# Down products of the second batch's experts by Strassen's scheme, with split weights kept in DRAM

**Trace summary.** The page is one execution under the profiler, slowest core; times in us unless marked ns, Lnnn a source line. Parts: engine busy times, 40 slices in busy tenths (PEclk is TensorE's granted clock), DMA queues, the critical chain, the costliest instruction groups (busy, mean ns, idle before and its releaser), DMA issues.

```text
span 1335.0 us, 21848 instructions
## 1 busy us (share of the span) xinstructions
PE 1324.9 (99%) x7902; PEld 1219.3 (91%) x7902; DVE 796.0 (60%) x1463; ACT 610.1 (46%) x1300; POOL 324.8 (24%) x370
## 2 busy tenths in 40 slices
PE   8999999999999999999999999999999999999998
PEld 7899999999889898999989898989899998989896
DVE  8877587577676464646455457646464645545452
ACT  7974454354526262525344354526252534435250
POOL 6654031405030213213030404030321304040200
PEclk9999999999999999999999999999999999999999
DMA  9723122212121222212131313222221212131211
GB/s 329 242 92 112 33 72 72 79 48 80 48 80 48 80 70 72 80 56 80 55 95 32 95 48 93 82 82 69 72 79 57 80 54 95 32 95 48 63 33 64
DMA packets 53018, 106.72 MB, mean 80 GB/s; under 512 B 5808, under 2 KB 15024, under 8 KB 52912
## 3 DMA queue, kind: packets, MB, share of 16 engines
q1 hardware_dynamic: 52912, 105.29, 25.4%
HBM read 102.12 MB, written 3.15 MB: 79 GB/s over the span
## 4 chain that ended last, share of the span: by engine, by line
PE 98%; DVE 1%; DMA 0%; issue 0%; POOL 0%; ACT 0%; SPq 0%; DVEq 0%; ACTq 0%; POOLq 0%
PE bank L674 43%; PE bank L737 39%; PE bank L734 10%; PE bank L593 2%; PE bank L576 2%; PE bank L560 1%; PE bank L602 0%; DMA k_sb<-kw 0%; PE bank L764 0%; POOL bias L468 0%; DVE prob L1225 0%; PE bank L787 0%; ACT hid_h L997 0%; DVE hid_l L1375 0%; PE bank L663 0%
## 5 line engine op out<-in xcount | busy, mean ns | idle before, releaser
L674 PE MATMUL bank<-xc_h,up_h 128*128 128x384 f32 x1120 | 375.6, 335 | 0.1
L674 PE MATMUL bank<-xc_h,up_l 128*128 128x384 f32 x1120 | 375.0, 335 | 0.0
L674 PE MATMUL bank<-xc_l,up_h 128*128 128x384 f32 x1120 | 374.8, 335 | 0.0
L737 PE MATMUL bank<-down_h,hid_l 128*128 128x512 f32 x768 | 299.7, 390 | 0.0
L737 PE MATMUL bank<-down_l,hid_h 128*128 128x512 f32 x768 | 299.6, 390 | 0.0
L737 PE MATMUL bank<-down_h,hid_h 128*128 128x512 f32 x768 | 299.4, 390 | 0.0
L484 POOL TENSOR_TENSOR up_raw<-up_raw 128x256 f32<-128x256 f32 x80 | 69.3, 866 | 892.4 <-DMA up_raw<-w_up 757.4
L1333 DVE TENSOR_TENSOR up_l<-up_raw,up_h 128x512 fp32r<-128x512 f32 (+1 forms) x234 | 202.8, 899 | 53.1 <-ACT up_h L930 52.0
L674 PEld LDWEIGHTS bank<-xc_h,up_h 128*128 128x128 f32 x1120 | 210.3, 188 | 4.2 <-issue 1.0
L674 PEld LDWEIGHTS bank<-xc_l,up_h 128*128 128x128 f32 x1120 | 210.2, 188 | 2.7
L674 PEld LDWEIGHTS bank<-xc_h,up_l 128*128 128x128 f32 x1120 | 210.3, 188 | 0.0
(11 more groups left out here) (130 smaller groups left out, 1445.7 us busy)
## 6 DMA issues: line engine op xcount, KB each, us to landing
up_raw<-w_up SPq DMA_DIRECT2D x80, 512.0 KB, 3.6
down_raw<-w_down SPq DMA_DIRECT2D x160, 256.0 KB, 2.7
v_sb<-vw SPq DMA_DIRECT2D x44, 256.0 KB, 4.7
k_sb<-kw SPq DMA_DIRECT2D x12, 288.0 KB, 7.1
q_sb<-qT SPq DMA_DIRECT2D x12, 256.0 KB, 5.7
out<-x_sb SPq DMA_DIRECT2D x11, 256.0 KB, 2.7
out<-x_sb SPq DMA_DIRECT2D x2, 128.0 KB, 2.8
nraw<-sizes SPq DMA_DIRECT2D x1, 2.0 KB, 2.8
```

Source lines behind the costliest of these rows:

```text
L674: mm = nc.tensor.matmul(ps[:, 0:HALF], a[quad % UP_BUFS][:, w, k, :], b[x][:, k, :], start=(n == 0 and not add), stop=(n == 5), skip_group ...
L737: mm = nc.tensor.matmul(ps[:], x[a][:, t // 3, t % 3 * P:t % 3 * P + P], w[b], start=start, stop=stop)
```

**Starting point.**

| | before |
|---|---|
| median of three runs | 1337.34 us (1337.31 to 1337.44) |
| span of the profiled execution | 1335.0 us |
| PE busy | 1324.9 us (99%) |
| DVE busy | 796.0 us (60%) |
| ACT busy | 610.1 us (46%) |
| POOL busy | 324.8 us (24%) |
| DMA, mean over the span | 106.72 MB, 80 GB/s |
| chain that ended last | PE 98%, DVE 1% |
| of it, up products (L674) | 43% |
| of it, down products of experts (L737) | 39% |

**Computes.**

```python
# N, D, E, F = 1536, 512, 8, 1024, all float32
logits = x @ w_gate
P = np.exp(logits - logits.max())
for _ in range(8):
    P /= P.sum(1, keepdims=True) + 1e-09
    P /= P.sum(0, keepdims=True) + 1e-09
    P *= N / E
for e in range(E):
    h = np.maximum(x @ w1[e], 0.0)
    ye = h @ w2[e]
    out += P[:, e:e + 1] * ye
```

**Patch.** In the expert steps of batch 0 (`GATE` to `FAST` - 1, computed as before) the split up weights of every quad (high and low of all seven operands, 1,792 KB) are saved to DRAM, and so are the split down weights: four sums of quarters of the down weights are formed by GpSimd for each pair of tiles and split, and three of the raw quarters' splits and the four sums' make 1,792 KB a pair. In the expert steps of batch 1 nothing is loaded raw: each quad loads 1,792 KB of split up weights, and each of the seven down products loads 1,024 KB of split down weights, into three buffers each. There the hidden features are multiplied by the gate before the down product (`share`, the gate's rows broadcast to all partitions), their sums are formed by GpSimd, and the down product is made by Strassen's scheme: seven products in two halves, 14 groups of 4 tiles x 3 multiplications of 384 columns, outputs on partitions, each added by VectorE to `totals`. In the last step the seven totals are joined, turned by TensorE (24 transposes of 128x128), copied and stored.

```diff
@@ names and places @@
+        up_kept = nc.dram_tensor("up_kept", [E * FP, P, 2 * SLOTS * 2 * P], F32)
+        down_kept = nc.dram_tensor("down_kept", [E, P, FT // 2, 2, 7 * 2 * P], F32)
...
+        FAST = blocks.index((1, HALVES))
+        FAST_QUAD = FP * FAST
+        FIRST_KEPT = FP * GATE
+        FIRST_TILE = FT * GATE
+        PAIRS_KEPT = (FAST - GATE) * FT // 2
+        ORDER = ("P1", "P5", "P3", "P7", "P6", "P2", "P4")
+        O11, T1, O22, T3, T2, O21, T4 = range(7)
...
@@ SyncE: what the first batch saves, what the second loads @@
+                def save_up(quad):
+                    sp.dma_start(up_kept[quad - FIRST_KEPT], up_hl[quad % UP_BUFS][:].rearrange("p c s k f -> p (c s k f)").bitcast(F32)).then_inc(up_saved[quad % UP_BUFS], 16)
+                def save_pair(s, p):
+                    e, buf = s - GATE, 2 * p % DOWN_BUFS
+                    sp.wait_ge(down_ready, s * FT + 2 * p + 2)
+                    sp.dma_start(down_kept[e, :, p, :, 0:2 * P], down_hl[:, :, buf, 0:2 * P].bitcast(F32)).then_inc(pair_saved[p % 2], 16)
+                    sp.dma_start(down_kept[e, :, p, :, 2 * P:6 * P], down_hl[:, :, buf + 1, :].bitcast(F32)).then_inc(pair_saved[p % 2], 16)
+                def save_sums(s, p):
+                    sp.wait_ge(dsum_ready, FT // 2 * (s - GATE) + p + 1)
+                    sp.dma_start(down_kept[s - GATE, :, p, :, 6 * P:14 * P], dsum_hl[:].rearrange("p c s d -> p c (s d)").bitcast(F32)).then_inc(dsum_saved, 16)
+                def load_fast_up(quad):
...
+                def load_fast_w(m):
+                    e, k = divmod(m, 7)
+                    if e < E:
+                        if m < 3:
+                            sp.wait_ge(up_ready, len(PIECES) * FAST_QUAD)
+                            sp.wait_ge(down_ready, FT * FAST)
+                            sp.wait_ge(down_summed, 4 * PAIRS_KEPT)
+                            sp.wait_ge(dsum_ready, PAIRS_KEPT)
+                        else:
+                            sp.wait_ge(group_done, 2 * (m - 2))
+                        for n in range(2):
+                            sp.wait_ge(pair_saved[n], 32 * (2 * e + 2))
+                        sp.wait_ge(dsum_saved, 16 * (FT // 2 * e + 4) if m != 2 else 16 * PAIRS_KEPT)
+                        slot = RECIPE[ORDER[k]][0]
+                        sp.dma_start(fast_w[m % 3][:].rearrange("p f c d -> p (f c) d").bitcast(F32), down_kept[e, :, :, :, slot * 2 * P:(slot + 1) * 2 * P]
+                                     .rearrange("p f c d -> p (f c) d")).then_inc(fast_w_in[m % 3], 16)
...
+                    next_down(tile + 2)
+                    next_down(tile + 3)
+                    if keep:
+                        save_pair(s, 0)
+                        save_sums(s, 0)
+                    next_down(tile + 4)
                     if s == 0:
                         next_up(quad + 5)
...
+                for s in range(FAST, STEPS):
+                    e, quad = s - FAST, s * FP
+                    load_share(e + 1)
+                    for i in range(FP):
+                        load_fast_up(quad + UP_BUFS + i)
+                    for k in range(7):
+                        load_fast_w(7 * e + 3 + k)
...
@@ GpSimd @@
+                def sum_down(s, p):
+                    tile, pair = s * FT + 2 * p, FT // 2 * (s - GATE) + p
+                    even, odd = down_raw[:, 0, :], down_raw[:, 1, :]
+                    s4, s1, s2, s3 = [dsum[:, n, :] for n in range(4)]
+                    pool.wait_ge(down_in[0], 16 * (tile // RAWS) + 16)
+                    pool.wait_ge(down_in[1], 16 * (tile // RAWS) + 16)
+                    pool.wait_ge(dsum_ready, pair)
+                    nc.gpsimd.tensor_tensor(s1, even[:, 2 * P:DM], odd[:, 2 * P:DM], ALU.add).then_inc(down_summed, 1)
+                    nc.gpsimd.tensor_tensor(s3, even[:, 0:2 * P], even[:, 2 * P:DM], ALU.subtract).then_inc(down_summed, 1)
+                    pool.wait_ge(down_summed, 4 * pair + 2)
+                    nc.gpsimd.tensor_tensor(s2, s1, even[:, 0:2 * P], ALU.subtract).then_inc(down_summed, 1)
+                    pool.wait_ge(down_summed, 4 * pair + 3)
+                    nc.gpsimd.tensor_tensor(s4, odd[:, 0:2 * P], s2, ALU.subtract).then_inc(down_summed, 1)
+                def mix_hidden(n):
+                    i = n % FP
+                    x = [hid_g[:, k, i, :] for k in range(7)]
+                    x12 = parts[:, C12, :]
+                    pool.wait_ge(scaled, 4 * n + 2)
+                    nc.gpsimd.tensor_tensor(x[T1], x12, x[O11], ALU.subtract).then_inc(mixed, 1)
+                    pool.wait_ge(scaled, 4 * n + 3)
+                    pool.wait_ge(mixed, 4 * n + 1)
+                    nc.gpsimd.tensor_tensor(x[T2], x[O22], x[T1], ALU.subtract).then_inc(mixed, 1)
+                    nc.gpsimd.tensor_tensor(x[T3], x[O22], x12, ALU.subtract).then_inc(mixed, 1)
+                    pool.wait_ge(scaled, 4 * n + 4)
+                    pool.wait_ge(mixed, 4 * n + 2)
+                    nc.gpsimd.tensor_tensor(x[T4], x[O21], x[T2], ALU.subtract).then_inc(mixed, 1)
...
@@ TensorE @@
+                def group(s, n, tiles):
+                    e, quad3 = s - FAST, s * FP + FP - 1
+                    k, half = divmod(n, 2)
+                    m = 7 * e + k
+                    ps, w = fast_bank(n), fast_w[m % 3]
+                    for f in tiles:
+                        if f == 0:
+                            pe.wait_ge(fast_w_in[m % 3], 16 * (m // 3 + 1))
+                            if n >= 4:
+                                pe.wait_ge(taken, GROUPS * e + n - 3)
+                            elif n == 0 and e == 0:
+                                pe.wait_ge(mix_copied, 1)
+                            elif n == 0:
+                                pe.wait_ge(taken, GROUPS * e - 1)
+                            elif n == 1:
+                                pe.wait_ge(scaled, 4 * (quad3 - FAST_QUAD) + 1)
+                            elif n == 2:
+                                pe.wait_ge(summed, 2 * quad3 + 1)
+                            else:
+                                pe.wait_ge(summed, 2 * quad3 + 2)
+                        pe.wait_ge(fast_ready, LOWS * e + (2 * f + k + 1 if k < 2 else 7 + k))
+                        x = (fast_h[:, k % 4, f, :], fast_l[:, k, f, :])
+                        for a, b in ((0, 0), (0, 1), (1, 0)):
+                            mm = nc.tensor.matmul(ps[:, 0:HALF], w[:, f, a, half * P:half * P + P], x[b],
+                                                  start=(f == 0 and a == b), stop=(f == FT // 2 - 1 and a == 1))
+                    if f == FT // 2 - 1:
+                        mm.then_inc(group_done, 1)
+                def fast_down(s):
+                    every, last = range(FT // 2), s == STEPS - 1
+                    group(s, 0, every[:-1])
+                    group(s, 1, every[:-1])
+                    p4(s * FP + FP - 1)
+                    group(s, 0, every[-1:])
+                    group(s, 1, every[-1:])
+                    for n in range(2, GROUPS):
+                        group(s, n, every)
+                        if n == GROUPS - 3 and not last:
+                            p1(s + 1, 0)
+                        if n == GROUPS - 2 and not last:
+                            p5(s + 1, 0)
+                        if n == GROUPS - 2 and last:
+                            pe.wait_ge(joined, 1)
+                            for t in range(QB // 2):
+                                turn_rows((a_ps[0], c_ps[0], b_ps[0])[t], ((O22, 0), (O22, 1), (T1, 0), (T1, 1)), t)
+                def turn_rows(ps, sources, t):
+                    for c, (k, half) in enumerate(sources):
+                        mm = nc.tensor.transpose(ps[:, c * P:c * P + P], totals[:, k, half, t * P:t * P + P], ident[:])
+                    mm.then_inc(rows_turned, 1)
+                def last_rows():
+                    done = GROUPS * E
+                    pe.wait_ge(taken, done - 1)
+                    for t in range(QB // 2):
+                        turn_rows((d_ps, b_ps[1], c_ps[1])[t], ((O21, 0), (O21, 1), (T4, 0)), t)
+                    pe.wait_ge(taken, done)
+                    for t in range(QB // 2):
+                        mm = nc.tensor.transpose(g_ps[:, t * P:t * P + P], totals[:, T4, 1, t * P:t * P + P], ident[:])
+                    mm.then_inc(rows_turned, 1)
...
@@ ScalarE @@
+                def high_sums(s, p):
+                    pair = FT // 2 * (s - GATE) + p
+                    act.wait_ge(down_summed, 4 * pair + 4)
+                    act.wait_ge(dsum_saved, 16 * pair)
+                    nc.scalar.copy(dsum_h, dsum[:]).then_inc(dsum_h_ready, 1)
...
+                    part = slice(0, FT // 2) if i is None else slice(i, i + 1)
+                    nc.scalar.copy(fast_h[:, k % 4, part, :], hid_g[:, k, part, :]).then_inc(fast_h_ready, 1)
...
@@ VectorE @@
+                def scale(e, out, src, half):
```

(102 more changed lines are left out.)

277 lines of the change are left out of this document (237 added, 40 removed).

**Predicted.** It took TensorE to bound the kernel nearly throughout: 1337.3 - 28.4 (fewer products) + 5 (end) + 6 (stalls) = 1320 us, set to 1318 us by leaning toward fewer stalls; range 1309 to 1338 us.

**Outcome.** Slower: a run takes 2.4% more time than it did.

| | before | after | all three orders changed (below) |
|---|---|---|---|
| median | 1337.32 us (4 runs) | 1369.48 us (1365.91 to 1371.02, 4 runs) | 1325.41 us (1325.32 to 1325.97, 4 runs) |
| ratio to before, 95% interval | | 1.0237 [1.0223, 1.0252] | 0.9908 [0.9892, 0.9925] |
| span of the profiled execution | 1335.0 us | 1369.2 us | 1324.2 us |

The change made the kernel 2.4% slower. The third column is a kernel with the same work and the same bytes, only with transfers issued in another order; it comes from the experiments. The profiled execution of the kernel after is its slowest run, 1371.02 us.

A forecast was written before the change was run, and what follows sets the result against it.

The forecast's parts named there:

- What the arithmetic saves: Down products of eight experts: 144 products of 512 columns become 168 of 384, 3.55 us less each, 28.4 us in all.
- The end, with its transposes: Kernel end: 24 transposes, a copy and the same store replace 0.48 us of VectorE; estimated cost 5 us.
- Room on VectorE and GpSimd: Added scaling, casts and sums fit: in a 29.28 us down phase VectorE is busy 13.97 us, GpSimd 10.58.
- Traffic: Expert steps: first-batch 305 GB/s, second-batch 252, against 335 with full queues; about 0.4 us stall in each of sixteen, 6 us.
- That last place: Second-batch down phase: the fourth product's 1 MB weights, behind a 1.8 MB load, arrive just as TensorE wants them.
- The prediction's way to the other side: Eight first-batch experts: saves ahead of raw loads delay splits, TensorE waits 4 us each; about 1346 us; slower, chance 0.16.
- The clock: First-batch experts, within the slower case: TensorE's clock possibly lowered after gaps; no separate size given.

**Why the prediction was wrong.**

It said 1318 us (range 1309 to 1338) and faster; the kernel took 1369.48 us against 1337.32. The main cause is the order in which SyncE, the engine that issues nearly all transfers, issues them: with the same work and the same bytes in another order the kernel takes 1325.41 us, 44 us less.

- What the arithmetic saves. Predicted: 144 products of 512 columns give way to 168 of 384 in each of eight experts, 3.55 us each, 28.4 us. Nearly right: a second-batch step that waits for nothing takes 351.68 / 6 = 58.61 us against 371.84 / 6 = 61.97, so 3.36 us each, 26.9 us.
- The end, with its transposes. Predicted 5 us; the last stretch takes 64.33 us against 64.68 and holds one expert's gain of 3.36, so the end costs 3.0 us.
- Room on VectorE and GpSimd. Right for the ordinary steps: with reordered transfers four of six take 61.97 us, as before the change, with 41 to 42 us of VectorE and 27 to 31 us of GpSimd work in each. Wrong for the first expert step, where VectorE also runs the gate's rounds: 76.0 us against 69.1, and still 75.8 with reordered transfers, where TensorE waits 4.0 us for those rounds and then runs 24 multiplications in 6.60 us instead of 4.16 (granted clock 0.79).
- Traffic. **This step failed.** The prediction compared the mean rate of a step, 305 GB/s, with a rate of full queues, 335, and allowed 0.4 us of waiting in each of sixteen experts, 6 us. The mean was about right (298 GB/s over six steps) and it does fit: with 7.3 MB more a step the engines moved 368. But waits are made by moments, not by means. All waits together, with the slower clock behind some of them, were 1369.2 - (1335.0 - 26.9 + 3.0) = 58.1 us where 6 were allowed: 7.0 in the first expert step, 9.1 in the six first-batch steps behind it, 27.7 at the turn between the batches, 13.7 in six second-batch steps, 0.5 ahead of all that. The reordered kernel has 13.1 of them left, 6.8 of these in the first expert step. In the down phases three of a step's four 1.8 MB saves were issued, shortly ahead of the 1 MB saves of the down sums, whose one buffer was then held for 9 to 10 us a time, while the product phase ran at 220 GB/s. The held buffer alone does not explain these steps: with the up saves issued by ScalarE and the loads reordered, the sums' saves still took 8.7 us and the six steps lost 1.1 us, while ScalarE's waits for raw down tiles, first expert step included, had fallen from 38.8 to 13.4 us. How much each of the two costs is open. At the turn the gate's row, an up load and a weight block were issued too late for their use: they were 12, 16 and 9 us in flight with the chain waiting on them. In each second-batch step a 1.8 MB load stood ahead of the fourth product's weights.
- That last place was seen. The prediction said that those weights arrive just as TensorE wants them; TensorE waited 9.0 us for them in six steps, at most 2.1 at a time, and in two of these steps the 72 multiplications behind the wait took 14.4 and 14.5 us instead of 12.9 (granted clock 0.88). With the fourth up load put behind the weight blocks, and the other two orders changed as well, the six steps went from 365.40 to 351.68 us. It was priced at 0.4 us a step and cost 2.3.
- The prediction's way to the other side (saves in the one queue ahead of the raw loads, so that splits come late, 4 us in each first-batch step, 1346 us) was right in kind: splits came late because transfers did. But the chain of these steps runs through the saves of sums that hold their buffer, and the loss was 1.5 us a step; the larger place, the turn, was not in it at all. The prediction took only periodic steps into account.
- The clock, which the prediction only named: around the longest gaps the granted clock stood at 0.85 of 2.4 GHz in the stretch from 850 to 905.6 us, where 42 multiplications took 9.22 us; the same 42 took 7.52 us in the reordered kernel. That is some 2 us of the turn's 27.7; the two slow stretches of the second-batch steps are 3.1 of their 13.7.

Five kernels with the same work and bytes tell the causes apart. The fourth up load of each second-batch step put behind the weight blocks: 1356.55 us. Loads at the turn reordered: 1356.36 us. Both: 1339.22 us. Saves spread over the step: 1356.11 us. All three: 1325.41 us. A first attempt at moving the saves made the kernel 61 us slower (1430.1 us), since it freed one buffer earlier and another later. With the saves in ScalarE's queue and both load changes, it took 1327.48 us. Open: why that second queue helps, and so much more (11.7 us) together with the load changes than alone (3.1 us, within the scatter of the runs), and why the gate's rounds come late in the first expert step.

**What to carry to other kernels.**

When a change turns weights into traffic, don't compare means: write down, for each buffer, when its transfer can be issued, how many bytes are asked for ahead of it at that moment, and when it must have landed; a single buffer that is freed by its save is held for the whole flight of the save (here 9 to 10 us for 1 MB issued behind 1.8 MB), and what matters is who else then stands behind the wait. Treat the turn between two regimes as a stretch of its own, since prefetch that is in time in a periodic step can be late there (27.7 of 58.1 us here). If a change with sound arithmetic comes out slower and the chain shows DMA flights of many times what the bytes need, reorder the issues before giving the change up: here it was the difference between 2.4% slower and 0.9% faster.

**What the runs showed of the hardware.**

- In two places of these traces a GpSimd operation with inputs in SBUF and VectorE's operations shut each other out for whole instructions. In the kernel after VectorE ran sums and splits back to back until 833.6 us; one of GpSimd's four additions and subtractions of one size, begun meanwhile, took eight times as long and ended 0.6 us after them:

```profile
828.23 5.99 POOL L715 TENSOR_TENSOR dsum<-down_raw 128x256 f32<-128x256 f32 x1 [17.91 <-DVE dsum_hl L1726]
834.17 0.74 POOL L716 TENSOR_TENSOR dsum<-down_raw 128x256 f32<-128x256 f32 x1
```

  The other way round, a VectorE operation of 0.17 us took 2.33 us beside a GpSimd one of 2.38. The Trainium skill ("SBUF — State Buffer", section "SBUF: two separate sides") describes the port pair that the two share as an "exclusive lock"; the trace agrees with these two pairs of numbers.
- A mix of 0.25 to 1.8 MB transfers, mostly writes to DRAM, kept 368 GB/s over 350 us with the DMA engines 93% busy. The first 40 us of the kernel before had 335 at 100%.
- The two halves of a gate row, 192 KB each when spread over 128 partitions in 512-byte pieces, were long in flight among other transfers: 11.7 us for the first half at the turn of the kernel after, 9.3 us in the median of eight.
